# Linear attention, MLP and expert layer in one kernel: last blocks tile by tile, gate values loaded by themselves, one decay operation per level

### What is the reference?

```python
for t in range(S):                                            # attention
    cur = einsum('bhd,bhe->bhde', u[None] * kt, vt)
    y[:, :, t] = einsum('bhd,bhde->bhe', rt, state + cur)
    state = wt[:, :, :, None] * state + einsum('bhd,bhe->bhde', kt, vt)
...
r = maximum(x @ w_in, 0.0); x = (r * r) @ w_out               # MLP
...
logits = x @ w_gate; expert_idx = argmax(logits)              # router
gate_w = softmax(logits)[expert_idx]
# row i goes to place counts[e] of expert e, if that is below capacity
h = maximum(einsum('ecd,edf->ecf', disp, w1), 0.0)
y = einsum('ecf,efd->ecd', h, w2)
out[i] = gate_w[i] * y[expert_idx[i], pos[i]]
```

### Which lines change?

- `update`: the scaling of the reads' right halves and of the keys' left halves, two VectorE operations of 256 columns, becomes one of 512 columns through an access pattern over both (`halves`). For this, reads and keys change places in the tile and on the host. The other readers of the tile (`diagonal`, `kk_rows`, `state_outputs`) take the new places; those lines are left out below.
- The last three slots of `project` of the last group go tile by tile: all of tile 0, then tile 1, with the transposes of tile 0 ahead of tile 1's last slot. `y_first` releases ScalarE's copy of tile 0. The logits take tile 0 and then tile 1 as before, but the transposes ahead of them are now those of tile 1 alone.
- Of the early table rows of expert 0, one tile instead of two is transposed between the logits and the ranks.
- The rows of expert 0 are no longer read a second time from `slots`; their gate values and row numbers go straight to `GT[0]` by three small loads, so the loads of expert 1's rows are issued at once. The copies of expert 0's gate values on VectorE fall away.
- In the last group's `fill`, the update of `tok` is left out and the order is changed; `chosen` is formed after the wait on the chain of small operations.
- The low split of expert 0's second weight chunk goes behind the low parts of its first rows, the third chunk's from behind f = 0 to behind f = 2.

```diff
@@ -85,6 +85,7 @@
         count_u = sb("count_u", [P, NE], U32)
+        GT = [sb(f"GT{a}", [P, MT, 2]) for a in range(NGT)]
 
@@ -119,7 +120,6 @@
         XG = [sb(f"XG{m}", [P, ROW], on=p2) for m in range(MT - 1)] + [X2[:, 1, :]]
-        GT = [sb(f"GT{a}", [P, MT, 2], on=p2) for a in range(NGT)]
         XH2 = sb("XH2", [P, KM, CAP], F32R, on=p2)
...
@@ -428,18 +426,19 @@
                 if e < NE:
-                    need(sp, gt_ready[m], e)
-                    if e == 0 and m == MT - 1:
+                    need(sp, gt_ready[m], e - 1)
+                    if e == 1 and m == MT - 1:
                         sp.wait_ge(xt2_done, MT)
                     sp.dma_start(XG[m][:, :], slot_rows(e, m)).then_inc(ld_x[m], 16)
 
             for m in range(MT):
-                load_rows(0, m)
-            for c in range(CH - 1):
-                load_part(RAW + c)
+                sp.dma_start(GT[0][:, m, :], slot_rows(0, m)[:, DM:ROW]).then_inc(ld_gt, 16)
             for m in range(MT):
                 load_rows(1, m)
-            load_part(RAW + CH - 1)
+                if m == 1:
+                    load_part(RAW)
+            for c in range(1, CH):
+                load_part(RAW + c)
             for e in range(NE):
...
@@ -579,7 +578,7 @@
                             last = nc.tensor.matmul(pair[t][to:to + n, a, q * P:q * P + C // 2],
-                                                    x[rows, c:c + n], right_of(x[rows, XW:2 * XW], c, l),
+                                                    x[rows, XW + c:XW + c + n], right_of(x[rows, 0:XW], c, l),
                                                     start=q == 0, stop=q == HP - 1)
...
@@ -671,23 +670,41 @@
 
-            def rows_back():
+            def project_last():
+
+                g, fs = NG - 1, range(NF - PL, NF)
                 for m in range(2):
+                    cols = slice(m * P, (m + 1) * P)
+                    for f in fs:
+                        if m == 0:
+                            pe.wait_ge(gl_ready, NF * g + f + 1)
+                        elif f == NF - 1:
+                            rows_back(0)
+                        for n, (ga, wa) in enumerate(((GH, 0), (GH, 1), (GL, 0))):
+                            last = nc.tensor.matmul(bank[6 + m][:, 0:DM], ga[(NF * g + f) % G3][:, cols],
+                                                    wout[wa][:, f, :], start=False, stop=f == NF - 1 and n == 2)
+                        if m == 1:
+                            last.then_inc(y_step, 1)
                     if m == 0:
-                        pe.wait_ge(x2_ready, 2 * NG - 1)
-                    else:
-                        pe.wait_ge(x2b_ready, 1)
-                    transposes(bank[m], X2[:, m, 0:DM], KM, x2t_done)
-
-            def logits():
-                pe.wait_ge(ld_gate, 16)
-                for m in range(2):
-                    pe.wait_ge((x2t_ready, x2tb_ready)[m], 1)
-                    for c in range(KM):
-                        last = nc.tensor.matmul(bank[0][:, m * NE:(m + 1) * NE], x2T[:, m, c * P:(c + 1) * P],
-                                                gate_sb[:, c, :], start=m == 0 and c == 0, stop=m == 1 and c == KM - 1,
-                                                skip_group_check=True)
-                last.then_inc(lg_done, 1)
+                        last.then_inc(y_first, 1)
+
+            def rows_back(m):
+                if m == 0:
+                    pe.wait_ge(x2_ready, 2 * NG - 1)
+                else:
+                    pe.wait_ge(x2b_ready, 1)
+                transposes(bank[m], X2[:, m, 0:DM], KM, x2t_done)
+
+            def logits(m):
+                if m == 0:
+                    pe.wait_ge(ld_gate, 16)
+                pe.wait_ge((x2t_ready, x2tb_ready)[m], 1)
+                for c in range(KM):
+                    last = nc.tensor.matmul(bank[0][:, m * NE:(m + 1) * NE], x2T[:, m, c * P:(c + 1) * P],
+                                            gate_sb[:, c, :], start=m == 0 and c == 0, stop=m == 1 and c == KM - 1,
+                                            skip_group_check=True)
+                if m == 1:
+                    last.then_inc(lg_done, 1)
 
@@ -740,21 +757,20 @@
                     if part(found, ROWS) is not None:
-                        rows_back()
+                        rows_back(1)
                     if part(found, LOGITS) is not None:
-                        logits()
+                        for m in range(2):
+                            logits(m)
                         pe.wait_ge(ld_early, 16 * MT)
                         pe.wait_ge(relu_ready, NF * NG)
-                        for m in range(2):
-                            first_rows_early(m)
+                        first_rows_early(0)
                     g = part(found, RANKS)
                     if g is not None:
                         if attn:
                             pe.wait_ge(sel[0], NMASK * (i + 1))
                         ranks(g)
                 if i == NG:
-                    for f in range(NF - PL, NF):
-                        project(i - 1, f)
+                    project_last()
 
...
@@ -775,7 +791,8 @@
 
-            first_rows_early(2)
+            for m in range(1, MT):
+                first_rows_early(m)
             pe.wait_ge(slot_ready, NG)
@@ -920,7 +937,10 @@
                 for m in range(1 if g == NG - 1 else 2):
-                    act.wait_ge(y_step, NF * (i - 1))
+                    if g == NG - 1:
+                        act.wait_ge(y_first, 1)
+                    else:
+                        act.wait_ge(y_step, NF * (i - 1))
                     need(act, scat[m], 16 * (used + 1))
@@ -1036,7 +1056,10 @@
                 act.wait_ge(yo_free[m], e + 1)
-                act.wait_ge(gt_ready[m], e + 1)
+                if e == 0:
+                    act.wait_ge(ld_gt, 16 * MT)
+                else:
+                    act.wait_ge(gt_ready[m], e)
                 nc.scalar.activation(YO[m], (bank[6], bank[7], bank[3])[m][:, 0:DM], ACT.Copy,
@@ -1081,10 +1104,13 @@
             def keys(i, t):
-                return KRW[t][i % 2][:, 0:XW]
-
-            def reads(i, t):
                 return KRW[t][i % 2][:, XW:2 * XW]
+
+            def halves(i, t, l):
+
+                L = 1 << l
+                x = KRW[t][i % 2][:, L:L + 1]
+                return bass.AP(x.tensor, x.offset, [x.ap[0], [XW - L, 2], [2 * L, XW // (2 * L)], [1, L]])
 
@@ -1104,11 +1130,10 @@
                     dve.wait_ge(upd[t], NL * i + l)
-                td = totals(i, t, l).rearrange("p (g two) -> p g two", two=2)
-                rh, lh = right_half(reads(i, t), l), left_half(keys(i, t), l)
-                tt(rh, rh, td[:, :, 0:1].to_broadcast([P, n, L]), ALU.mult)
-                tt(lh, lh, td[:, :, 1:2].to_broadcast([P, n, L]), ALU.mult)
-                tt(KRW[t][i % 2][:, off[l + 1]:off[l + 1] + n], td[:, :, 0], td[:, :, 1], ALU.mult).then_inc(upd[t], 1)
+                td = totals(i, t, l).rearrange("p (g two o) -> p two g o", two=2, o=1)
+                x = halves(i, t, l)
+                tt(x, x, td.to_broadcast([P, 2, n, L]), ALU.mult)
+                tt(KRW[t][i % 2][:, off[l + 1]:off[l + 1] + n], td[:, 0, :, 0], td[:, 1, :, 0], ALU.mult).then_inc(upd[t], 1)
 
@@ -1263,12 +1288,18 @@
                 nc.vector.tensor_scalar(pen, pos, float(CAP), float(1 << 20), ALU.is_ge, ALU.mult)
-                tt(earlier[:, 0, :], earlier[:, 1, :], oh[:, 1, :], ALU.add)
-                link(tt(pos, pos, base, ALU.add))
-                tt(slot_f, pos, pen, ALU.add)
-                tt(slot_u[:, :], pos, pen, ALU.add).then_inc(slot_ready, 1)
-                dve.wait_ge(slot_ready, g + 1)
-                link(nc.vector.tensor_scalar_add(tok, tok, float(2 * P)))
+                if g < NG - 1:
+                    tt(earlier[:, 0, :], earlier[:, 1, :], oh[:, 1, :], ALU.add)
+                    link(tt(pos, pos, base, ALU.add))
+                    tt(slot_u[:, :], pos, pen, ALU.add).then_inc(slot_ready, 1)
+                    dve.wait_ge(slot_ready, g + 1)
+                    link(nc.vector.tensor_scalar_add(tok, tok, float(2 * P)))
+                else:
+                    link(tt(pos, pos, base, ALU.add))
+                    n[0] += 1
+                    tt(slot_f, pos, pen, ALU.add).then_inc(gate_chain, 1)
+                    tt(slot_u[:, :], pos, pen, ALU.add)
+                    tt(earlier[:, 0, :], earlier[:, 1, :], oh[:, 1, :], ALU.add).then_inc(slot_ready, 1)
                 assert n[0] == NCH
@@ -1350,25 +1381,22 @@
             def gates(e, m):
-                dve.wait_ge(ld_x[m], 16 * (e + 1))
+                dve.wait_ge(ld_x[m], 16 * e)
                 need(dve, yo_free[m], e - 1)
                 tail = XG[m][:, DM:ROW].bitcast(U32)
                 tt(GT[e % NGT][:, m, :].bitcast(U32), tail, tail, ALU.bitwise_or).then_inc(gt_ready[m], 1)
 
             dve.wait_ge(places_ready, 1)
+            dve.wait_ge(gate_chain, NCH * NG)
```

(26 more changed lines are left out.)

### What did one profiled run look like?

One profiled execution on the slowest core, in us unless ns is written; L12 is line 12 of the kernel. 1 busy time (PEld: TensorE's weight loads), 2 busy tenths in 40 slices (PEclk: granted clock), 3 DMA queues, 4 the chain that ended last, 5 costly groups with the idle time before them and its releaser, 6 DMA issues.

```text
span 474.8 us, 15158 instructions
## 1 busy us (share of the span) xinstructions
PE 442.7 (93%) x6249; PEld 420.7 (89%) x6249; DVE 319.3 (67%) x867; ACT 251.7 (53%) x515; POOL 51.9 (11%) x64
## 2 busy tenths in 40 slices
PE   3769999999999999999999999999998899999993
PEld 3659999999999999999999999988897789989993
DVE  4996965757786778687868648557446867678410
ACT  1443775356535653565356565573546865686420
POOL 6000000000000100000000000222030333331201
PEclk9995999999999999999999999989999989999998
DMA  7950675690140024001000175524775988520000
GB/s 261 373 192 14 252 251 203 235 364 5 43 146 1 3 66 156 2 3 37 3 1 3 37 275 192 168 83 133 274 252 156 321 305 262 190 59 1 30 17 26
DMA packets 35645, 64.02 MB, mean 135 GB/s; under 512 B 3597, under 2 KB 21951, under 8 KB 35569
## 3 DMA queue, kind: packets, MB, share of 16 engines
q1 hardware_dynamic: 33264, 58.47, 36.0%
q0 software_dynamic: 2304, 4.47, 2.5%
HBM read 51.36 MB, written 14.19 MB: 138 GB/s over the span
## 4 chain that ended last, share of the span: by engine, by line
PE 76%; DVE 9%; DMA 5%; issue 5%; ACT 2%; POOL 1%; SPq 0%; ACTq 0%; POOLq 0%; DVEq 0%
PE bank L670 22%; PE bank L656 21%; PE pair L581 7%; PE bank L850 5%; PE bank L803 4%; DMA out<-X,GT 3%; PE bank L857 2%; PE pair L543 2%; PE pair L803 2%; DVE W L1081 2%; DVE AD L1129 1%; DVE KRW L1109 1%; PE pair L818 1%; PE bank L818 1%; PE pair L637 1%
## 5 line engine op out<-in xcount | busy, mean ns | idle before, releaser
L656 PE MATMUL bank<-XH,W 128*128 128x256 f32 x576 | 122.4, 290 | 0.0
L670 PE MATMUL bank<-W,GH 128*128 128x384 f32 x384 | 101.8, 346 | 0.0
L656 PEld LDWEIGHTS bank<-XH,W 128*128 128x128 f32 x576 | 97.4, 193 | 0.8
L656 PE MATMUL bank<-XL,W 128*128 128x256 f32 x288 | 82.1, 285 | 0.0
L980 ACT ACTIVATE RB<-bank 128x256 f32<-128x256 f32 x96 | 36.7, 382 | 62.2 <-PE bank L656 61.4
L670 PEld LDWEIGHTS bank<-W,GH 128*128 128x128 f32 x384 | 64.0, 188 | 1.2
L670 PE MATMUL bank<-W,GL 128*128 128x384 f32 x192 | 64.8, 337 | 0.0
L889 ACT ACTIVATE GH<-GG 128x256 fp32r<-128x256 f32 x96 | 40.2, 418 | 36.6 <-PE bank L670 35.0
L581 PE MATMUL pair<-KRW 48*64 48x32 f32 (+1 forms) x2304 | 47.7, 232 | 12.5 <-DMA KRW<-in_krw 6.2
L581 PEld LDWEIGHTS pair<-KRW 48*64 48x64 f32 (+1 forms) x2304 | 41.9, 147 | 19.2 <-issue 7.8
L1166 DVE TENSOR_TENSOR GL<-GG,GH 128x256 fp32r<-128x256 f32 x96 | 40.6, 422 | 26.3 <-ACT GH L889 26.0
(11 more groups left out here) (154 smaller groups left out, 736.3 us busy)
## 6 DMA issues: line engine op xcount, KB each, us to landing
raw<-in_moe_w SPq DMA_DIRECT2D x23, 768.0 KB, 7.8
stage<-in_moe_w SPq DMA_DIRECT2D x9, 768.0 KB, 8.3
KRW<-in_krw SPq DMA_DIRECT2D x12, 512.0 KB, 6.3
slots<-X SPq DMA_DIRECT2D x8, 579.0 KB, 4.3
VV<-in_v SPq DMA_DIRECT2D x12, 288.0 KB, 8.7
XG<-slots SPq DMA_DIRECT2D x16, 193.0 KB, 2.9
KRW<-in_krw SPq DMA_DIRECT2D x12, 256.0 KB, 6.5
stage<-in_moe_w_in SPq DMA_DIRECT2D x4, 768.0 KB, 7.1
```

The source lines that it names most:

```text
L656: last = nc.tensor.matmul(bank[4 + f % 2][:, 0:2 * P], win[wa][:, c, f * P:(f + 1) * P], xa[:, c, :], start=n == 0, stop=n == 3 * KM - 1)
L670: last = nc.tensor.matmul(bank[6 + m][:, 0:DM], ga[(NF * g + f) % G3][:, cols], wout[wa][:, f, :], start=f == 0 and n == 0, stop=f == NF - ...
```

### How long did it take before?

| | before |
|---|---|
| median of 3 runs | 479.26 us (474.99 to 480.08) |
| profiled execution, its own time | 476.76 us |
| span of the profile | 474.8 us |
| mean granted TensorE clock | 0.975 |
| TensorE matmul busy | 442.7 us (93%) |
| VectorE busy | 319.3 us (67%) |
| ScalarE busy | 251.7 us (53%) |
| GpSimd busy | 51.9 us (11%) |

### What happened to the run time?

The edit saved 0.62% of the run time.

| | before | changed |
|---|---|---|
| median, 20 runs each | 478.27 us (473.90 to 481.57) | 475.08 us (470.43 to 480.88) |
| ratio of the runs | | 0.9938, 95% interval 0.9909 to 0.9966 |
| profiled execution, its own time | 476.76 us | 473.16 us |
| span of the profile | 474.8 us | 471.1 us |
| VectorE busy | 319.3 us | 313.1 us |

The account below looks back on a forecast made before the run. TensorE was taken as the bound, VectorE counting only where TensorE waits. Terms 1.4 + 1.2 + 0.8 = 3.4 us took 479.26 to 475.9 us; put at 475.3 given the 476.76 us profiled execution and run spread, range 471.5 to 479.5.

Parts of the forecast that it names:

- the decay at the start: First group, VectorE nearly always busy: merging 12 operation pairs saves at most 1.9 us, put at 1.4 us.
- the end of the last MLP blocks: Behind the last MLP products: tile-by-tile order, earlier ranks and a shorter chain save 1.2 us together.
- the gate value loads: Expert 0: without the chain through a 5.55 us load of expert 1's rows, 0.8 us of TensorE idle time goes.
- the time at half clock: Start: the 0.50 clock stretch stays as it is, since the gap ahead of it moves but does not close.
- The decay elsewhere: Beyond the first group: 60 of the 72 decays lie beside a full TensorE and are worth nothing.
- the logits: Last MLP blocks: tile 0 is done nine products earlier, its copy and transposes hide behind tile 1; 0.3 us.
- The ranks: Behind the logits: with one set of early transposes less ahead of them, they start about 0.6 us earlier.
- The shorter chain of small operations: Behind the last MLP products: the shorter end of this chain gives 0.3 us.
- moved splits: Expert 0's weight splits: they should arrive in time at their later places; no size given.
- The way to a slower kernel: Changed gaps bring a second 0.50 clock stretch of about 12 us, costing 6 us, ending near 482 us.

Follow-up runs that it names:

- second comparison: The changed kernel run once more against the kernel before, on one chip: ratio 0.9940 (0.9903 to 0.9977), medians 473.64 and 477.20 us.
- new end: Kernel before with only the tile-by-tile end, single early tile, shorter chain of small operations and moved splits: ratio 1.0020 (0.9980 to 1.0059).

### Why was the prediction right, and where its steps were not?

The forecast was 475.3 us, by 1.4 us for the decay at the start, 1.2 us for the end of the last MLP blocks and 0.8 us for the gate value loads. The kernel came out at 475.08 us, 3.2 us below before, and 3.6 us below in a second comparison (2.7 and 2.9 us by the means). The total was right in part by luck. Its first and largest term did not arrive at all, a part that it had put at nothing gave about half a us, the second term came out at less than half, and the time at half clock, left out of the sum, gave part of the rest. Its base was off too: it started from 479.26 us, the median of three runs, where 20 runs had 478.27 us, and then went 0.6 us below its own sum of 475.9 us.

Eight profiles stand behind what follows: the kernel before, the changed kernel twice, and five kernels that have one or two of its three parts. Half clock is time at which TensorE was granted 1.2 GHz instead of 2.4; a slot is one of 16 steps of an MLP group, and the head is all ahead of the second group.

**The main cause** is three small and separate savings, none of which stands out alone: with one part of the change alone the kernel took 1.0012 (decay), 0.9974 (loads) and 1.0020 (new end) of the time before, each with 1 in its interval, and with all three 0.994 twice. In a fit over 138 runs of these kernels, with each run's time at half clock (2 x (1 - mean granted clock) x span) taken out, the parts are worth 0.86, 0.58 and 0.48 us (standard errors 0.26 to 0.28), 1.9 us together; for the last two this is about twice the error, and the profiles below are what speaks for them. The rest of the 3 us goes in part with less time at half clock: 20.4 us a run in the second comparison against 22.8 before, 0.8 us worth at the fit's 0.345 us for each us. In the first it was 22.2 us, 0.2 us worth against the same 22.8, as the clocks of the runs before beside it are not on record, and some 0.6 us of the difference of the means stays without a cause there. Whether the change brings the shorter half clock about or chance did is not settled, as that time has a standard deviation of 6 us among runs of the same kernel.

**The decay at the start: 1.4 us forecast, 0 to 0.3 us found.** First, the size. The forecast took the difference of mean durations, 433 + 417 - 689 = 161 ns, and a discount. But neighbouring VectorE operations overlap. In the kernel before two such operations and the next one start 0.33 and 0.34 us apart:

```profile
19.08 0.42 DVE L1109 TENSOR_TENSOR KRW<-KRW 128x256 f32<-128x256 f32 x1
19.41 0.42 DVE L1110 TENSOR_TENSOR KRW<-KRW 128x256 f32<-128x256 f32 x1
19.75 0.18 DVE L1111 TENSOR_TENSOR KRW<-KRW 128x32 f32<-128x32 f32 x1
```

That is 0.67 us from the first to the third. In the changed kernel it is 0.60 us:

```profile
18.13 0.68 DVE L1135 TENSOR_TENSOR KRW<-KRW 128x512 f32<-128x512 f32 x1
18.73 0.18 DVE L1136 TENSOR_TENSOR KRW<-KRW 128x32 f32<-128x32 f32 x1
```

These two distances, 0.67 and 0.60 us, are also the medians over all decays of the two traces. So one merged pair saves 0.07 us, not 0.16, and twelve save 0.8 us. The Trainium skill ("Perfetto Trace Analysis", section "Optimizing Scalar/DVE Operations") states that an operation's fixed overhead for reaching its data looks about twice as long in a profile as the time for which it keeps the engine busy, since the other half overlaps with the next instruction. An estimate by that page is that a merge saves about half of what durations show; 0.07 of 0.16 us agrees.

Second, even that did not come through. In the changed kernel TensorE stood for 0.96 us at 20.0 us for nothing that the profile shows, and VectorE waited for its product:

```profile
20.03 0.96 issue
21.47 0.43 DVE L1147 COPY_PREDICATED AD<-mask,pair 128x256 f32<-128x256 uint32 x1 [1.26 <-PE pair L580]
```

Such a stop, of 0.75 to 1.13 us, is in all four traces with the merged operation and in two of the four without it. The three weight splits behind the levels begin, counted from the landing of the second load of `KRW` that VectorE waits for (8.2 us before, 7.6 us changed), after 17.3 us in the two kernels with neither merge nor stop, 17.9 and 18.0 us in the two with the stop alone, and 17.5 to 17.6 us in the four with both. So beside the same stop the merge is worth about 0.4 us there, and the stop costs as much or more; whether the merge makes the stop likelier is open. At the second MLP group nothing of it is left: with the same 10.2 us at half clock it starts at 85.57 and 85.87 us with the merged operation and at 85.60 and 85.86 us without it, and with 17.1 us at 88.36 and 88.30 us.

**The decay elsewhere: forecast as worth nothing, 0.5 to 0.7 us found.** The forecast called the other 60 operations worthless, since TensorE is full beside them. From the second MLP group to the last slot the four kernels with the merged operation take 221.2 to 221.5 us, the four without it 221.6 to 222.3 us, 0.65 us apart in the mean. The windows from 88 to 305 us show where it comes from, before, then changed, then before with the merged operation as its only difference:

```profile
88.00:305.00 217.00, 215.73 (x3647) 208.86 (x3647) 158.08 (x554) 116.58 (x294) 8.76 (x8) 1.00 0.25 86
```

```profile
88.00:305.00 217.00, 216.22 (x3649) 209.19 (x3648) 153.69 (x504) 116.53 (x294) 9.00 (x8) 1.00 0.26 89
```

```profile
88.00:305.00 217.00, 216.26 (x3636) 209.49 (x3629) 153.64 (x512) 116.36 (x295) 8.82 (x8) 1.00 0.26 89
```

TensorE's idle time falls from 1.27 to 0.78 us; it is 0.74 to 0.78 us in the four kernels with the merge and 1.27 to 1.33 us in the four without. Its longest single cause were waits for the decay operation:

```profile
PE pair L581 <- DVE KRW L1111: 1.0, 3, 0.3
```

becomes

```profile
PE pair L580 <- DVE KRW L1136: 0.6, 3, 0.2
```

A digit 9 in a slice hid 1.3 us of idle time in 217 us.

**The half clock, forecast as unchanged.** It is what the traces differ by most. TensorE falls to 1.2 GHz in or behind its gap of about 30 to 33 us in all eight traces, but for 6.8, 10.2, 13.7 or 17.1 us, and each 3.4 us more puts the second MLP group 1.4 us later: 84.2, 85.6 to 85.9, 86.9 and 88.3 us. The same holds without regard to which parts of the change a kernel has. The 1.3 us that the changed trace was ahead after the start are this, to within 0.3 us. The Trainium skill ("TensorE: Matmul & The Clock Gate", section "What's actually happening") states that the clock's periods do not start with the kernel, so the point of the change varies from run to run; two profiles of the same changed kernel, with the drop at 31.6 us in one and at 34.2 us in the other, agree.

**The end of the last MLP blocks: 1.2 us forecast, 0.2 to 0.7 us found.** The single comparison showed 1.35 us, but the changed kernel's trace had no half clock there and the one before had 3.4 us; the two profiles of the changed kernel itself differ by 1.2 us for that (14.8 and 16.0 us from the last MLP slot to expert 0). With the same 3.4 us it takes 16.0 us with the new end and 16.2 to 16.7 us in the four kernels with the old one, 0.4 us more in the mean; with 6.8 us the new end takes 17.1 to 17.2 us. By steps, each from the last MLP slot on: the logits start 0.28 us earlier (7.04 instead of 7.32 us) but their last product only 0.10 us earlier (8.44 instead of 8.54 us), against 0.3 us forecast. The ranks, forecast 0.6 us earlier, gained only that 0.10 us at full clock: their second step starts at 10.40 and 10.42 us in two kernels with the old end, at 10.31 and 10.30 us in two with the new end. This is the step that failed: the forecast took the early transposes to be what the ranks wait for. The only trace it had shows that stretch at a granted clock of 0.82:

```profile
314.00:320.00 6.00, 5.19 (x35) 4.84 (x35) 4.13 (x16) 5.30 (x8) 0.00 (x0) 0.82 0.33 98
```

At full clock, in the kernel with the merged decay alone, the old order's transposes were over just as VectorE had its counts ready, at 315.83 us, and TensorE went on with the ranks without a gap:

```profile
315.57 0.39 PE L701 MATMUL bank<-ident,under_HL 128*128 128x128 f32 x2
315.88 0.39 PE L692 MATMUL pair<-oh,before 128*128 128x16 f32 x2
```

With one transpose set less, TensorE waits instead:

```profile
PE pair L712 <- DVE earlier L1247: 0.6, 1, 0.6
```

Where the half clock falls on the transposes they do come last: the first step of the ranks starts at 10.76 and 11.10 us in the two kernels with the old end where it did, and at 10.47 us in a kernel with the new end where it did, instead of 10.06 to 10.17 us at full clock. So one transpose set less is worth 0.3 us or more in such an execution, and 0.1 us in the others.

The shorter chain of small operations gave what was forecast: 2.21 us instead of 2.50 us from the ranks to the products with 0/1 matrices at full clock, 0.29 us. No cost of the moved splits is seen in these profiles; they were not measured by themselves.

**The gate value loads: 0.8 us forecast, 0.1 to 0.9 us found.** The mechanism holds. The wait

```profile
PE pair L543 <- DMA XG<-slots: 0.8, 1, 0.8
```

is gone in all kernels with the new loads, where the stretch from expert 0's products for its third tile of rows to its output products is 5.70 to 5.71 us. But without them it was 6.56, 5.82 and 6.00 us in three kernels: the load lands at different times, and the forecast had sized the term on the longest of them. The mean is 0.4 us, and the fit over 138 runs gives 0.58 us (0.28).

**The way to a slower kernel,** a second long half clock stretch, did not happen in the median. Single runs show it, and not only with the change: by their mean clock the runs of the changed kernel had up to 32.5 us at half clock, those before up to 39.5 us. With the new end alone it was 26.6 us on average, and the mean was 0.7 us above before.

What stays open: why the half clock lasts 6.8 us in one execution and 17.1 in another, with TensorE busy in all of the 4 us from 38 to 42 us in the profiles of before and changed; whether the change makes it shorter; and whether the experts' stretch gives back part of what the loads save.

### What carries over to other kernels?

Before sizing a wait or a term from one profile, read the granted clock of that stretch: here the 1.3 us gained at the start and some 0.9 us of the 1.35 us gained behind the MLP went with the clock and not with the code. A profile of one execution also says which of two engines arrives last only for the clock that it ran at. When VectorE operations are merged, take the gain from the starts of neighbouring operations and not from their mean durations. And where the parts of a change are worth half a microsecond each, time them with each run's clock beside its time, since one profile or ten runs of a part alone can't show them.

### What did the runs show of the hardware?

- A us of TensorE at 1.2 GHz cost this kernel 0.345 us (standard error 0.018) over 138 runs, and 0.4 us in the head (1.4 us for 3.4 us). Why it is less than half a us was not tested.
- The changed kernel's executions lie between 470.4 and 480.9 us on one chip, and their mean clock between 0.966 and 0.985.
- Most of that spread is time at half clock: with the time at half clock and the parts taken out, the standard deviation of 138 runs' times is 1.2 us, against 2.4 us without the clock.
- Two VectorE operations of 256 columns that take 0.42 us each start 0.33 us apart; the merged one of 512 columns takes 0.68 us and the next starts 0.60 us behind it.
